# TensorE's attention program written out for all pairs, and its transposes wait without an increment ahead of them

**Trace summary.** One profiled execution on the slowest core, in us unless ns is written; L12 is line 12 of the kernel. 1 busy time (PEld: TensorE's weight loads), 2 busy tenths in 40 slices (PEclk: granted clock), 3 DMA queues, 4 the chain that ended last, 5 costly groups with the idle time before them and its releaser, 6 DMA issues.

```text
span 826.5 us, 16211 instructions
## 1 busy us (share of the span) xinstructions
PE 766.8 (93%) x5887; PEld 671.9 (81%) x5888; DVE 433.5 (52%) x818; ACT 246.7 (30%) x617; POOL 206.5 (25%) x227
## 2 busy tenths in 40 slices
PE   5899999985599999999499999999999999999997
PEld 4677776764489899999388999999989999999996
DVE  3788888887644442255556444443444444434332
ACT  4666666653233331243110121121121112112111
POOL 6444555440112331042488510010010001000000
PEclk9999999998699999999699999999999999999999
DMA  6466665538387662396332120020001002001001
GB/s 129 120 179 174 158 167 174 159 107 261 99 281 253 241 202 82 97 335 236 90 102 77 26 76 0 0 76 0 0 28 48 0 0 76 0 0 39 1 0 39
DMA packets 89326, 85.37 MB, mean 103 GB/s; under 512 B 62928, under 2 KB 64080, under 8 KB 88784
## 3 DMA queue, kind: packets, MB, share of 16 engines
q1 hardware_dynamic: 80640, 57.02, 22.7%
q0 software_dynamic: 4208, 14.95, 6.2%
q10 hardware_dynamic: 4448, 13.01, 4.4%
HBM read 64.78 MB, written 20.19 MB: 103 GB/s over the span
## 4 chain that ended last, share of the span: by engine, by line
PE 81%; DVE 8%; DMA 4%; SPq 3%; issue 2%; DVEq 1%; ACT 1%; ACTq 0%; POOLq 0%
PE bank L1002 24%; PE bank L1013 23%; PE bank L950 10%; PE bank L964 8%; PE bank L814 4%; PE bank L736 4%; DVE p_t L1288 2%; PE bank L772 2%; PE bank L778 2%; DMA w_sb<-in_moe_w_dram 2%; DVE neg_max L1268 1%; SPq L467 1%; PE bank L823 1%; DVE neg_max L1265 1%; PE bank L988 1%
## 5 line engine op out<-in xcount | busy, mean ns | idle before, releaser
L1576 DVE TENSOR_SCALAR g_sb<-bank,alpha_sb 128x384 f32<-128x384 f32 x96 | 59.3, 618 | 214.3 <-PE bank L1002 214.0
L1223 ACT CAST g_hi<-g_sb 128x384 fp32r<-128x384 f32 x96 | 49.5, 515 | 322.8 <-DVE g_sb L1578 322.8
L1002 PE MATMUL bank<-u_hi,wi_hi 128*128 128x384 f32 x384 | 130.5, 340 | 1.4 <-DVE u_lo L1549 1.4
L1002 PE MATMUL bank<-u_hi,wi_lo 128*128 128x384 f32 x384 | 130.5, 340 | 0.0
L1002 PE MATMUL bank<-u_lo,wi_hi 128*128 128x384 f32 x384 | 130.0, 339 | 0.0
L1013 PE MATMUL bank<-wo_hi,g_hi 128*128 128x512 f32 x285 | 111.8, 392 | 1.8 <-DVE g_lo L1582 1.8
L1013 PE MATMUL bank<-wo_lo,g_hi 128*128 128x512 f32 x285 | 112.7, 395 | 0.0
L1013 PE MATMUL bank<-wo_hi,g_lo 128*128 128x512 f32 x285 | 112.5, 395 | 0.0
L950 PEld LDWEIGHTS bank<-rows_t,w_sb 128*128 128x128 f32 x832 | 96.4, 195 | 2.6 <-DVE rows_t L1491 1.5
L950 PE MATMUL bank<-rows_t,w_sb 128*128 128x128 f32 x832 | 96.6, 278 | 1.1 <-DVE rows_t L1491 1.1
L1109 ACT ACTIVATE p_sb<-bank,neg_max 128x128 f32<-128x128 f32 (+2 forms) x144 | 78.1, 553 | 61.7 <-DVE neg_max L1268 37.4
(11 more groups left out here) (196 smaller groups left out, 1181.8 us busy)
## 6 DMA issues: line engine op xcount, KB each, us to landing
w_sb<-in_moe_w_dram ACTq DMA_DIRECT2D x6, 2048.0 KB, 7.9
w_sb<-in_moe_w_dram SPq DMA_DIRECT2D x6, 2048.0 KB, 9.7
w_sb<-in_moe_w_dram SPq DMA_DIRECT2D x16, 512.0 KB, 4.4
v_nat<-in_v_dram SPq DMA_DIRECT2D x32, 128.0 KB, 2.4
y_out<-in_moe_w_out_dram POOLq DMA_DIRECT2D x16, 256.0 KB, 2.9
out_dram<-y_out SPq DMA_DIRECT2D x16, 256.0 KB, 2.8
qk_nat<-in_q_dram SPq DMA_DIRECT2D x30, 128.0 KB, 2.4
qk_nat<-in_k_dram SPq DMA_DIRECT2D x30, 128.0 KB, 2.4
```

The costliest lines, as they stand in the source:

```text
L1002: last = pe.matmul(dst, w[:, j, P * f:P * f + P], u[:, j, :], start=z == 0, stop=z == len(terms) - 1)
L1223: act.copy(g_hi[:, f % GB, :], g_sb[:, f % 2, :]).then_inc(g_hi_done, 1)
L1576: dve.tensor_scalar(g, a, 0.0, alpha_sb[:, f:f + 1], ALU.min, ALU.mult).then_inc(neg_done, 1)
```

**Timings so far.**

- median of 3 runs: 828.66 us (825.16 to 831.78)
- profiled execution, its own time: 828.31 us
- its span in the profile: 826.5 us
- PE busy, share of the span: 93%
- DVE busy: 52%
- PE instructions: matmuls / weight loads: 5887 / 5888
- attention (pair 0 to 15): 10.5 to 199 us
- mean granted clock of PE: 0.975 of 2.4 GHz

**Computes.**

```python
# attention: q, k, v are (4, 8, 576, 64): 32 heads, 576 positions, 64 wide
scores = scale * np.matmul(q, k.transpose(0, 1, 3, 2))
scores = np.where(block_i >= block_j, scores, -1e9)      # blocks of 64 positions
scores = scores - np.max(scores, axis=-1, keepdims=True)
attn = np.exp(scores)
attn = attn / (np.sum(attn, axis=-1, keepdims=True) + 1e-09)
x = np.matmul(attn, v)                                   # then (4 * 576, 512)
# first layer: 8 experts, top 1, skipped where x @ w_skip <= 0; hidden width 1024
# second layer: h = x @ w_in; g = max(h, 0) + alpha * min(h, 0); y = g @ w_out; width 2048
```

**Change tried.** The loop over four pairs is written out, so that each pair is given by a constant and all waits of PE's attention are for constants. The three increments of `turns_begun` go away, and the waits ahead of them belong to the transposes that follow.

```diff
@@ tails_turned
                 for z in range(2):
                     pe.wait_ge(qk_loaded[par][z], 24 * n + 24 * par)
-                pe.sem_inc(turns_begun, 1)
                 src = qk_nat[:, par, 2 * FULL].rearrange("p h d -> p (h d)")
                 halves_turned(ring_banks, Q_TAILS, src).then_inc(qk_tr, 1)
@@ PE's attention
             pair(0, 0, first=True)
-            with pe.Fori(1, PAIRS - 3, HP) as n:
-                for z in range(HP):
-                    pair(n + z, 1 - z % 2, z)
-            pair(PAIRS - 3, 1, 0)
-            pair(PAIRS - 2, 0, 1)
-            pair(PAIRS - 1, 1, 2, last=True)
+            for n in range(1, PAIRS):
+                pair(n, n % 2, (n - 1) % HP, last=n == PAIRS - 1)
```

More of the change, by code:

```diff
@@ L299, in program @@
         qk_tr = sem("qk_tr")
-        turns_begun = sem("turns_begun")
         qk_evac = sem("qk_evac")
```

**Forecast.** The prediction took the attention to be bound by a cycle through PE and DVE. Saving 0.2 us a pair over 15 pairs gives 3 us: 828.66 - 3 = 825.6 us, between 820.5 and 830 us.

**After the run.** The kernel now needs 0.8% less time.

| | before | changed |
|---|---|---|
| median | 828.82 us (825.16 to 831.78, 6 runs) | 821.66 us (818.31 to 822.61, 6 runs) |
| ratio, 95% interval | | 0.992 (0.9897 to 0.9944) |
| profiled execution, its own time | 828.31 us | 821.57 us |
| its span | 826.5 us | 819.7 us |
| mean granted clock of PE | 0.975 | 0.970 |

The kernel is 7.2 us (0.8%) faster. The period is from one start of the tail step's score matmuls (L772 before, L769 after) to the next.

The account below looks back on a forecast made before the run.

Parts of the forecast that it names:

- a cycle through PE and DVE: In the attention, PE and DVE wait on each other in turn; one turn takes 11.26 us, and only savings on PE's part count.
- 0.11 + 0.21 = 0.32 us a pair: Most that removing increments could save: 0.11 us of issue ahead of the tails' transposes, 0.21 us inside the 14 transposes.
- the bound: At most 0.32 us a pair could go, from the increments ahead of the tails' transposes and inside the 14 transposes.
- The 0.044 us for one transpose: Pace from the 16 transposes, 0.71 / 16; it made 14 transposes 0.62 us, so 0.21 of their 0.83 us was excess.
- the 0.2 us that was taken: Estimated saving per pair from the missing increments on PE's chain, since the waits stay and the transposes carry them.
- constants in place of registers: In the attention's wait counts, constants replacing registers were claimed to save nothing that could be seen.
- the jumps show no gap: At the loop's return, the claim was that no gap of its own shows.
- 0.09 us between the last score matmul and the transposes behind it: Excess read as the price of one increment: transposes start 0.22 us after the last score matmul, against 0.13 us between matmuls.
- fetching the written-out program: Strongest opposing case: PE waits for instructions, 0.5 us in each of 12 pairs, giving 832 us; given little weight.
- 3 us of gain: Total saving forecast for the attention: 0.2 us a pair over 15 pairs.
- the likeliest class, within 1%: Whole kernel's time within 1% of before: chance 0.83, against 0.10 for over 1% faster and 0.07 for over 1% slower.

**Why the prediction was right, and where its steps were not.**

**The main cause.** A pair of the attention takes 10.90 us in place of 11.27 us. From the tail step's score matmuls of pair 1 to those of pair 14 it was 176.88 - 30.75 = 146.13 us and is 170.56 - 28.86 = 141.70 us, 4.4 us less, of a gain that was measured at 7.2 us and, timed once more, at 5.7 us. Two things make it up in nearly equal parts. With all pairs written out but all increments kept the same stretch took 174.12 - 30.18 = 143.94 us: 2.2 us come from counts that are constants and no longer registers, and 2.2 us from the missing increments. A loop that ran just once over twelve pairs, with registers and increments, kept the period at 11.28 us and the time at 827.53 us (ratio 1.0004), so it isn't the jumps. The traces' records of PE's queue show the registers' part directly: two register instructions stand on the chain in each pair of the loop, each moves what follows by 0.095 us, and 0.19 us is what a pair written out takes less.

**Where a pair loses it.** Both parts lie in one place of the pair: from the end of the DVE operation that frees the output banks to the score matmuls behind the 16 and 14 transposes it was 1.79 us and is 1.43. There PE has been waiting, nothing is queued ahead, and the transposes are short: 16 of them start within 0.49 us. Three increments put behind the 2.30 us of probabilities times v left the period at 10.89 to 10.92 us. PE's queue had run ahead there: the three are recorded about a microsecond before the matmuls ahead of them ended. Behind the wait it has no such lead, and an increment ahead of the transposes starts when the wait ends, with the first weight load 76 ns behind its start.

The Trainium skill, TensorE: Matmul & The Clock Gate, "Back-to-back issue gap", gives a floor of about 25 ns on matmul starts for 1 to 64 columns. The starts of the 16 transposes lie 0.49 / 15 = 33 ns apart on average, above that floor, but in the changed kernel they come in twos some 3 ns apart, and each has a weight load of 0.13 to 0.14 us beside it. Whether issuing or the weight loads set their pace no run shows. By the Trainium skill, Perfetto Trace Analysis, "Sequencer-only Instruction (DRAIN, etc)", a sequencer is ready for the next instruction only after it has pushed its semaphore update, and the profile's window leaves that tail out. The traces agree: the increment is recorded with 51 ns and the next weight load starts 76 ns after it began, 25 ns beyond its record. The idle time behind the wait was 0.14 us with an increment there and 0.04 without, though the chain as a whole regained the difference.

**Step by step.**

- That the attention is bound by a cycle through PE and DVE, and that only what is saved on PE's part of the chain counts: held. The other pieces of the chain kept their lengths.
- That 0.11 + 0.21 = 0.32 us a pair could go, of which 0.2 us would: the places were right, both shrank, by 0.09 and 0.18 us, and the wake gave another 0.10 us. The measured 0.37 us is more than the bound, because the bound left out the 0.14 us of issue ahead of the q and k transposes. The 0.044 us for one transpose isn't its pace: the 0.71 us of 16 holds the 0.22 us in which the last one finishes, and the starts lie 33 ns apart.
- That all of this was the increments': wrong. They are worth 0.18 us of a pair, close to the 0.2 us that was taken, which was an estimate between nothing and the bound; that it came so close is luck.
- That constants in place of registers save nothing that can be seen: this is the step that failed. They save 0.19 us a pair, half of what the traces account for. The trace before had the evidence: the period that ends with pair 13, written out with its increments, was 11.07 us. The loop's pairs were compared with each other, at 11.27 us, and a gap was looked for at the jumps and not the registers' part in every pair. That the jumps show no gap held: the two periods with a jump were 11.28 us.
- That 0.09 us between the last score matmul and the transposes behind it shows the price of an increment: wrong. The same 0.22 us from start to start stood there without it.
- That fetching the written-out program could cost up to 6 us: it cost nothing; 0.48 MB in the loop that ran once, at a ratio of 1.0004.
- The time, 825.6 us, was 3.9 us too high, since 3 us of gain stood for 7.2. Of the 4.2 us by which the gain was too small, 1.4 us are in the pairs (4.4 against 3), and without the 2.2 us of the registers it would have been the other way; the rest isn't in the pairs.
- The range, 820.5 to 830 us, and the likeliest class, within 1%, held. They held by their width: 821.66 us lies 1.2 us from the range's end, and the registers' part and what came on top of the pairs stood in no term of the sum.

**What stays open.** 7.2 or 5.7 us against 4.4 us. Behind the attention, which the change doesn't touch, the profiled executions took 826.5 - 199.0 = 627.5 us before and 819.7 - 192.2 = 627.5 us after, but 824.7 - 192.8 = 631.9 us when the changed kernel was profiled again. So the two first ones differ by 6.8 us in the attention alone: 1.6 us up to pair 0's tail step, 0.3 in the first period, 4.4 from pair 1 to pair 14, 1.5 the other way in pair 15, and 1.9 at the end. The end differs without the change too: there PE in the kernel before was idle for 1.40 us, for v, and ran 16 matmuls in 3.79 us, while the kernel whose loop ran once, with the same instructions there, was idle for 0.42 us and took 2.37. The start doesn't follow the increments: pair 0's tail step came at 18.78 us before and at 17.19 and 17.73 us in the two profiles of the changed kernel, but with five increments also at 17.72 and with one at 18.59 us. The kernel with three increments behind the long matmuls, whose pairs take nearly the same, 141.76 us, was 3.6 us below the kernel before by its medians (ratio 0.9943). Gains of 7.2, 5.7 and 3.6 us for nearly the same pairs speak for scatter around the 4.4 us, but don't prove it.

**What to carry to other kernels.**

An extra instruction on PE's queue costs by where it stands: directly behind a wait that holds, and between short matmuls, it is on the path; behind 2.3 us of long matmuls three of them were free. The same goes for wait counts that must be computed in registers: of some 14 register instructions a pair, the two on that part of the chain account for the whole 0.19 us. Where a loop's pairs and written-out pairs with the same work stand in one trace, their difference is the price of the loop. A gap that opens at one place of an issue-bound stretch can close at another, so a single gap that shrinks is no gain until the period has been read.

**What the runs showed of the hardware that was not expected.**

- An increment ahead of the q and k transposes, behind the wait that holds, lengthened the wake from 0.04 to 0.14 us, and yet the period rose only from 10.90 to 10.92 us; with five others in place the wake's 0.09 us made no difference that the period shows (about 11.08 us with and without it).
- PE's jump at the end of the loop's body is recorded with 0.22 to 0.23 us, and the period around it is 11.28 us, no longer than its neighbours.
- The granted clock moved between kernels in stretches that the change barely touches. In windows of 5 us (columns: window, its length, PE busy and instructions, granted clock, share and GB/s of the DMA engines) the changed kernel has

```profile
170.00:175.00 5.00, 5.00 (x94) 1.00 0.28 62
175.00:180.00 5.00, 3.59 (x28) 0.67 0.01 2
```

and the kernel before

```profile
180.00:185.00 5.00, 3.50 (x52) 1.00 0.01 2
190.00:195.00 5.00, 3.23 (x28) 0.74 0.97 338
```

Both have PE idle for 1.4 to 1.5 us ahead of the first transposes of pair 15. Behind it the changed kernel's clock was at its lower level, 1.2 GHz, for part of the window (0.67 granted), and the period to pair 15's tail step was 12.39 us, in its two profiles and in that with three increments behind the long matmuls (12.38). In the kernel before it didn't fall there, and that period was 10.93 us; it fell in the window from 190 us, behind another 1.40 us of idle time, and there the last 16 matmuls of probabilities times v took 3.79 us in place of 2.37. What decides between the two wasn't tried.
